# A feed-forward stage in which the two products alternate pair by pair

### Which function is being tuned?

```
x = attention(q, k, v, a)              # gated linear attention, 4 x 8 heads, 768 steps
x = moe(x)                             # 3072 tokens, each to one of 8 experts or passed on
h = x @ w_in                           # [3072, 384] @ [384, 2048]
sp = np.where(h > 20.0, h, np.log1p(np.exp(np.minimum(h, 20.0))))
g = h * np.tanh(sp)
out = g @ w_out                        # [3072, 2048] @ [2048, 384]
```

### What does the change do?

The first product of one pair and the second product of another alternate on TensorE, in an order written out in full; the second product runs pair by pair into four output accumulators that stay in PSUM through the group. Two pair buffers instead of three are left for the first product (`HELD` names each pair's buffer, `BEFORE` the pair whose gate has to be done first), and the next group's turned tokens use the second one. Gated blocks live in four rotating buffers. ScalarE writes every high part and GpSimd every low part; ScalarE and VectorE take one pair from its first exponential to its high part before the next. The inputs are double buffered, the loops unrolled.

```diff
@@ -1196,156 +1196,164 @@
...
+    TB, GB = 4, 4
...
+    x_hi = [sb(f"x_hi{i}", [P, KD, T], F32R) for i in range(2)]
+    x_lo = [sb(f"x_lo{i}", [P, KD, T], F32R) for i in range(2)]
...
+    g_hi = [sb(f"g_hi{i}", [P, 2, T], F32R) for i in range(GB)]
+    g_lo = [sb(f"g_lo{i}", [P, 2, T], F32R) for i in range(GB)]
...
+    pairs = [ps[:, 0:2], ps[:, 2:4]]
+    HELD = (0, 1, 0, 1, 0, 0, 1, 0)
+    BEFORE = (None, None, 0, 1, 2, 4, None, 5)
+    psH = [pairs[b] for b in HELD]
+    psT = [ps[:, 2], ps[:, 3], ps[:, 2], ps[:, 3]]
+    psT0 = [ps[:, 2], ps[:, 3], ps[:, 0], ps[:, 1]]
+    psO = [ps[:, 4 + tt] for tt in range(GT)]
...
+    def spent(n):
+
+        i, j = divmod(n, NP)
+        return (o_sum, i * GT + GT) if j == NP - 1 else (used, i * (NP - 1) + j + 1)
...
+            def first_exp(i, j):
+                n = i * NP + j
+                if n >= TB:
+                    act.wait_ge(lo_ok, n - TB + 1)
+                for f in range(2):
+                    act.wait_ge(h_sum, 2 * n + f + 1)
+                    act.activation(tb[j % TB][:, f], psH[j][:, f], ACT.Exp).then_inc(e_ok, 1)
...
+            def high(i, j):
+                n = i * NP + j
+                act.wait_ge(g_ok, 2 * n + 2)
+                if n >= GB:
+                    act.wait_ge(*spent(n - GB))
+                act.activation(g_hi[j % GB][:], tb[j % TB][:], ACT.Copy).then_inc(hi_ok, 1)
...
+            x_high(0, range(GT))
+            for i in range(NG):
+                for j in range(NP):
+                    if i and j == 1:
+                        result(i - 1, (0, 1))
+                    first_exp(i, j)
+                    if i and j == 1:
+                        result(i - 1, (2, 3))
+                    if i + 1 < NG and j == 4:
+                        x_high(i + 1, (0, 1))
+                    if i + 1 < NG and j == 7:
+                        x_high(i + 1, (2, 3))
+                    log(i, j)
+                    second_exp(i, j)
+                    high(i, j)
+            result(NG - 1, range(GT))
...
+            def square(i, j):
+                n, t = i * NP + j, tb[j % TB]
+                dve.wait_ge(e_ok, 2 * n + 2)
...
+            def gate(i, j):
+                n, t = i * NP + j, tb[j % TB]
+                dve.wait_ge(u_ok, n + 1)
+                for f in range(2):
+                    dve.scalar_tensor_tensor(t[:, f], t[:, f], 1.0, psH[j][:, f], ALU.subtract, ALU.mult)\
+                       .then_inc(g_ok, 1)
...
+            x_low(0, range(GT))
+            for i in range(NG):
+                for j in range(NP):
+                    square(i, j)
+                    if i + 1 < NG and j == 4:
+                        x_low(i + 1, (0, 1))
+                    if i + 1 < NG and j == 7:
+                        x_low(i + 1, (2, 3))
+                    gate(i, j)
...
-                for j in range(NP - 1):
+                n = i * NP + j
+                pool.wait_ge(hi_ok, n + 1)
+                if n >= GB:
+                    pool.wait_ge(*spent(n - GB))
+                pool.tensor_tensor(g_lo[j % GB][:], tb[j % TB][:], g_hi[j % GB][:].bitcast(F32), ALU.subtract)\
+                   .then_inc(lo_ok, 1)
+
+            for i in range(NG):
+                for j in range(NP):
                     low(i, j)
...
+            def turn(i, tts):
+                for tt in tts:
+                    if i:
+                        pe.wait_ge(g_ok, (i - 1) * 2 * NP + (7 if tt < 2 else 13) + tt % 2)
+                    pe.wait_ge(x_in[tt], i * 16 + 16)
...
+            def first(i, j):
+                if j == 0:
+                    pe.wait_ge(xlo_ok, i * GT + GT)
+                for f in range(2):
+                    if j == 0 and i:
+                        pe.wait_ge(g_ok, (i - 1) * 2 * NP + 2 * (NP - 1) + f + 1)
+                    if j == 6 and i + 1 < NG:
+                        pe.wait_ge(xlo_ok, (i + 1) * GT + f + 1)
+                    if BEFORE[j] is not None:
+                        pe.wait_ge(g_ok, i * 2 * NP + 2 * BEFORE[j] + f + 1)
+                    cols = slice((2 * j + f) * P, (2 * j + f + 1) * P)
...
+                    mm.then_inc(h_sum, 1)
+
+            def second(i, j):
+                pe.wait_ge(lo_ok, i * NP + j + 1)
+                for tt in range(GT):
+                    if i and j == 0:
...
+                        mm = product(psO[tt][:, 0:DM], (g_hi[j % GB][:, f, cols], g_lo[j % GB][:, f, cols]),
+                                     (wo_hi[:, 2 * j + f], wo_lo[:, 2 * j + f]), j == 0 and f == 0, j == NP - 1 and f == 1)
+                    if j == NP - 1:
...
+                    elif tt == GT - 1:
+                        mm.then_inc(used, 1)
+
+            turn(0, range(GT))
+            for i in range(NG):
+                more = i + 1 < NG
+                first(i, 0)
+                first(i, 1)
+                if i:
+                    second(i - 1, 7)
+                first(i, 2)
+                second(i, 0)
+                first(i, 3)
+                second(i, 1)
+                first(i, 4)
+                if more:
+                    turn(i + 1, (0, 1))
+                second(i, 2)
+                second(i, 3)
+                first(i, 5)
+                first(i, 6)
+                second(i, 4)
+                first(i, 7)
+                if more:
+                    turn(i + 1, (2, 3))
+                second(i, 5)
+                second(i, 6)
+            second(NG - 1, 7)
...
```

More of the change, by code:

```diff
@@ L1198, in feed_forward @@
     NP = KF2 // 2
-    HB, TB = 3, 4
+    TB, GB = 4, 4
     xg = sb("xg2", [P, GT, DM])
-    x_hi = sb("x_hi", [P, KD, T], F32R)
-    x_lo = sb("x_lo", [P, KD, T], F32R)
+    x_hi = [sb(f"x_hi{i}", [P, KD, T], F32R) for i in range(2)]
+    x_lo = [sb(f"x_lo{i}", [P, KD, T], F32R) for i in range(2)]
     tb = [sb(f"tb{i}", [P, 2, T]) for i in range(TB)]
-    g_hi = sb("g_hi", [P, KF2, T], F32R)
-    g_lo = sb("g_lo", [P, KF2, T], F32R)
+    g_hi = [sb(f"g_hi{i}", [P, 2, T], F32R) for i in range(GB)]
+    g_lo = [sb(f"g_lo{i}", [P, 2, T], F32R) for i in range(GB)]
     ob = sb("ob", [P, GT, DM])
     ps = ctx.enter_context(nc.psum_tensor("ps_ffn", [P, 8, 512], F32))
-    psH = [ps[:, 2 * b:2 * b + 2] for b in range(HB)]
-    psT = [ps[:, b] for b in (4, 5, 0, 1)]
-    psO = [ps[:, 6], ps[:, 7]]
+    pairs = [ps[:, 0:2], ps[:, 2:4]]
[5 more added lines that the diff above has]
+    psO = [ps[:, 4 + tt] for tt in range(GT)]
     (wi_hi, wo_hi), (wi_lo, wo_lo) = loads.hi, loads.lo
@@ L1213, in feed_forward @@
     wo_hi, wo_lo = (w.rearrange("p (k f) -> p k f", k=KF2) for w in (wo_hi, wo_lo))
-    x_in = sem("x2_in"); turned = sem("x2_turned"); xhi_ok = sem("x2_hi_ok"); xlo_ok = sem("x2_lo_ok")
+    x_in = [sem(f"x2_in{tt}") for tt in range(GT)]
+    turned = sem("x2_turned"); xhi_ok = sem("x2_hi_ok"); xlo_ok = sem("x2_lo_ok")
     h_sum = sem("h2_sum"); e_ok = sem("exp_ok"); cl = sem("clamped"); n_ok = sem("n_ok"); ln_ok = sem("ln_ok")
-    u_ok = sem("u_ok"); g_ok = sem("gated"); hi_even = sem("g_hi_even"); hi_odd = sem("g_hi_odd")
-    lo_ok = sem("g_lo_ok"); lo_last = sem("g_lo_last")
+    u_ok = sem("u_ok"); g_ok = sem("gated"); hi_ok = sem("g_hi_ok"); lo_ok = sem("g_lo_ok"); used = sem("g_used")
     o_sum = sem("o_sum"); o_ok = sem("o_ok"); out_stored = sem("out_stored")
-    ticks = {e: sem(f"ticks_f_{e}") for e in ("sp", "pe", "pool")}
+    def spent(n):
+        i, j = divmod(n, NP)
+        return (o_sum, i * GT + GT) if j == NP - 1 else (used, i * (NP - 1) + j + 1)
     with nc.Block() as block:
@@ L1223, in _, with load @@
         def _(sp):
-            sp.dma_start(xg[:], tokens(x_all)[:, 0:GT]).then_inc(x_in, 16)
+            def load(i):
+                for tt in range(GT):
+                    if i:
+                        sp.wait_ge(turned, (i - 1) * GT + tt + 1)
+                    n = i * GT + tt
+                    sp.dma_start(xg[:, tt:tt + 1], tokens(x_all)[:, n:n + 1]).then_inc(x_in[tt], 16)
             def store(i):
                 for tt in range(GT):
[L1228 to L1235, removed]
+                    n = i * GT + tt
+                    sp.wait_ge(o_ok, n + 1)
+                    sp.dma_start(tokens(out)[:, n:n + 1], ob[:, tt:tt + 1]).then_inc(out_stored, 16)
+            load(0)
+            for i in range(NG):
+                if i + 1 < NG:
+                    load(i + 1)
+                if i:
+                    store(i - 1)
             store(NG - 1)
             sp.wait_ge(out_stored, NT * 16)
[L1239 to L1247, removed]
-                for j in range(NP - 1):
-                    low(i, j)
         @block.scalar
@@ L1253, in _, with x_high @@
             act.preload_act_table_set(LOG_EXP)
[L1255 to L1258, removed]
-            def first_exp(i, j):
[L1261 to L1264, removed]
+            def x_high(i, tts):
+                for tt in tts:
+                    act.wait_ge(turned, i * GT + tt + 1)
```

(108 more changed lines are left out.)

### Where does the old version spend its time?

The page is one execution under the profiler, slowest core; times in us unless marked ns, Lnnn a source line. Parts: engine busy times, 40 slices in busy tenths (PEclk is TensorE's granted clock), DMA queues, the critical chain, the costliest instruction groups (busy, mean ns, idle before and its releaser), DMA issues. The chain is left out here.

```text
span 1055.7 us, 14915 instructions
## 1 busy us (share of the span) xinstructions
PE 901.6 (85%) x5358; PEld 766.9 (73%) x5359; DVE 534.7 (51%) x636; ACT 402.0 (38%) x504; POOL 313.2 (30%) x236
## 2 busy tenths in 40 slices
PE   0169699999997835999999489999989989989988
PEld 0015499999997315878787377978968969869778
DVE  6958455656563562111111058268087185383581
ACT  6687633334442610101111046165164262452460
POOL 8760244444442412122222113024032032040140
PEclk9999699999998966999999899999999999999999
DMA  9000112323222441254453100010100100100000
GB/s 383 20 0 0 31 49 72 127 74 106 92 73 81 211 193 61 101 198 164 153 188 121 60 30 1 23 38 0 60 0 15 45 0 15 45 0 22 8 1 30
DMA packets 22767, 76.27 MB, mean 72 GB/s; under 512 B 2418, under 2 KB 14708, under 8 KB 19412
## 3 DMA queue, kind: packets, MB, share of 16 engines
q1 hardware_dynamic: 20564, 69.23, 18.1%
q0 software_dynamic: 2176, 6.69, 2.0%
HBM read 63.32 MB, written 12.59 MB: 72 GB/s over the span
## 5 line engine op out<-in xcount | busy, mean ns | idle before, releaser
L1245 POOL TENSOR_TENSOR g_lo<-tb,g_hi 128x1024 fp32r<-128x1024 f32 x42 | 104.6, 2490 | 329.9 <-ACT g_hi L1276 316.8
L1355 PE MATMUL ps_ffn<-x_hi,w_ffn_hi 128*128 128x512 f32 x288 | 116.5, 404 | 27.5 <-DVE tb L1325 26.4
L1355 PE MATMUL ps_ffn<-w_ffn_hi,g_hi 128*128 128x384 f32 x384 | 129.3, 337 | 0.0
L1357 PE MATMUL ps_ffn<-w_ffn_hi,g_lo 128*128 128x384 f32 x384 | 128.4, 334 | 0.0
L1356 PE MATMUL ps_ffn<-w_ffn_lo,g_hi 128*128 128x384 f32 x384 | 128.3, 334 | 0.0
L1315 DVE TENSOR_SCALAR tb<-tb 128x1024 f32<-128x1024 f32 x48 | 39.8, 829 | 162.9 <-ACT tb L1264 162.9
L1357 PE MATMUL ps_ffn<-x_hi,w_ffn_lo 128*128 128x512 f32 x288 | 114.9, 399 | 0.0
L1356 PE MATMUL ps_ffn<-x_lo,w_ffn_hi 128*128 128x512 f32 x288 | 114.6, 398 | 0.0
L1175 PEld LDWEIGHTS ps_moe<-xT,w_expert 128*128 128x128 f32 x768 | 90.8, 197 | 6.5 <-issue 2.5
L1175 PE MATMUL ps_moe<-xT,w_expert 128*128 128x128 f32 x768 | 91.0, 280 | 2.1 <-issue 2.1
L1125 ACT ACTIVATE hid<-ps_moe 128x512 f32<-128x512 f32 x32 | 19.1, 597 | 185.9 <-PE ps_moe L1175 155.7
(11 more groups left out here) (188 smaller groups left out, 1685.2 us busy)
## 6 DMA issues: line engine op xcount, KB each, us to landing
w_expert<-w_in SPq DMA_DIRECT2D x16, 1536.0 KB, 9.8
qk<-qk_in SPq DMA_DIRECT2D x24, 384.0 KB, 3.2
cos<-a_re_in SPq DMA_DIRECT2D x4, 1152.0 KB, 12.1
sin<-a_im_in SPq DMA_DIRECT2D x4, 1152.0 KB, 14.4
v<-v_in SPq DMA_DIRECT2D x24, 192.0 KB, 3.1
x_all<-x_sb SPq DMA_DIRECT2D x4, 1152.0 KB, 5.5
xg<-x_all SPq DMA_DIRECT2D x6, 768.0 KB, 4.6
out<-ob SPq DMA_DIRECT2D x24, 192.0 KB, 1.9
```

Source lines behind the costliest of these rows:

```text
L1245: pool.tensor_tensor(g_lo[:, 2 * j:2 * j + 2], tb[j % TB][:], g_hi[:, 2 * j:2 * j + 2].bitcast(F32), ALU.subtract).then_inc(lo_ok, 1)
L1355: pe.matmul(out_ap, l_hi, r_hi, start=start, stop=False)
L1357: return pe.matmul(out_ap, l_lo, r_hi, start=False, stop=stop)
```

### What were the times without the change?

| what | value |
|---|---|
| time, median of 3 | 1057.28 us (1057.22 to 1057.72) |
| span of the profiled execution | 1055.7 us |
| TensorE busy over the span | 901.6 us (85%) |
| VectorE, ScalarE, GpSimd busy over the span | 534.7, 402.0, 313.2 us |
| feed-forward, first matmul to last result | 611.1 to 1053.3 us |
| matmuls of the first product | 864, starts 0.23 us apart at the full clock |
| matmuls of the second product | 1152, starts 0.17 us apart at the full clock |
| idle TensorE waiting for the gate (page, first product) | 26.4 us in all |

### What was expected?

The serial chain, 9.07 us a pair against TensorE's 8.45, was taken as the limit. First gate 621, pairs 426, first products 16, half clock 5 to 10, tail 8: near 1076, less overlaps; predicted 1074 us, range 1048 to 1097.

### What happened to the run time?

The edit cost 2.2% of the run time.

| | before | after |
|---|---|---|
| time, median | 1057.25 us (4 runs) | 1080.64 us (4 runs, 1074.86 to 1082.52) |
| ratio | | 1.0218, 95% interval 1.0178 to 1.0257 |
| span of the profiled execution | 1055.7 us | 1073.1 us (that run took 1074.86 us) |
| feed-forward, first matmul to last result | 442.2 us (611.1 to 1053.3) | 466.1 us (604.7 to 1070.8) |

The kernel became 2.2% slower (1.8 to 2.6%). The stage that was changed is 23.9 us longer in the trace; that it also begins 6.4 us earlier comes from the stages ahead, which the diff does not touch.

The account below looks back on a forecast made before the run.

Parts of the forecast that it names:

- The limit of the gain: Feed-forward stage: TensorE's matmuls and turns fill about 405 of 442 us, so the change can give back at most some 35 us.
- The hold by GpSimd: Next pair's clamp on VectorE waits for the end of GpSimd's low part, which takes 2.41 us, 2.58 from high part's end.
- The length of a step from one high part to the next: Chain of ScalarE, VectorE and GpSimd: one pair costs 9.07 us against TensorE's 8.45, over 47 pairs 426 us.
- The pairs whose first product has to wait for the gate just before: Pairs 5 and 0 wait for the previous gate, then their own first product: 1.2 and 1.7 us each, 16 in all.
- the half clock: TensorE's idle stretches may bring a lower clock, some 2 us a group, 5 to 10 us in all.
- Start and tail: Ends of the stage: first gate done near 621; high, low, last second product and result at the end take 8 us.
- The end of the sum: Stage's end: the terms added up put it near 1076 us in place of 1053, less some for overlaps.
- overlaps counted twice: Whole sum: an unspecified amount taken off the end near 1076 us; the predicted time was 1074 us.
- The way to the other side: GpSimd hardly delays the clamp, chain under 8 us a pair, TensorE limits at 8.45: about 1030 us; faster given 0.2.

### Why the forecast of a slower kernel was right, and what in its sum was off

The main cause: in the changed kernel each pair of hidden blocks goes through ScalarE, VectorE and GpSimd as one serial chain, 8.88 us a pair, while TensorE needs about 8.45 us a pair. TensorE, which set the time before, waits for the chain now, and the feed-forward stage takes 466.1 us instead of 442.2. The chain is that long because ScalarE takes the next pair's first exponentials only after the high part of the pair before, just when GpSimd starts the low part, and the clamp behind those exponentials does not finish until GpSimd has. With the same work and only the first exponentials moved ahead of the high part, the kernel took 1022.21 us instead of 1080.64, and less than the 1057.25 before the change. The 47 steps from pair to pair take 444.1 us, where TensorE at 8.45 us would need 397: 20 us of the difference is 8.88 against 8.45 us, and 26.8 us is what the eleven steps into pairs 5 and 0 take beyond 8.88, because their first product has to wait for the gate just before. With the low part on VectorE these eleven steps were as long as in the changed kernel, most others fell to 7.72 us, and that was enough to make the kernel faster than it was before the change.

Point by point:

- The limit of the gain. The prediction said that TensorE's matmuls and turns are 405 of the stage's 442 us, so that at most some 35 us could be won. The bound held: with the exponentials ahead of the high part the stage took 416.2 us (601.9 to 1018.1), 26.0 less than before the change. The kernel as a whole was 35 us faster, but some 9 us of that lie ahead of the stage, which began at 601.9 instead of 611.1 us in the profiled runs, so that the agreement with 35 is chance. Running the two products pair by pair is sound; what the change did to the other engines' order ate its gain and more.
- The hold by GpSimd. It was read from a cast that lasted 1.81 us beside GpSimd's low part and ended 0.55 us after it. The clamp does the same: 2.0 us in the median, and its end lies 0.55 us behind GpSimd's. With the low part put on VectorE the clamp took 0.69 us and the step 7.72 us, and the kernel took 1042.19 us. With the low part done twice on GpSimd 36 steps were longer by 2.04 us each, and the kernel took 1149.31 us. So in these steps GpSimd's time is on the chain.
- The length of a step from one high part to the next, forecast at 9.07 us and measured at 8.88. The clamp behind GpSimd's end needs 0.55 and not 0.69 us, and GpSimd starts nearer to the high part's end (0.08 us, not 0.17). Over 47 steps that is 9 us too much.
- The pairs whose first product has to wait for the gate just before (pairs 5 and 0). Forecast: 16 us for the wait itself, and 5 to 10 us for the half clock. Measured: 26.8 us for both together over 11 steps. TensorE idled 27.8 us for gates ahead of the turns; after one such idle stretch of 3.2 us the granted clock fell to 0.50 (the 1.2 GHz level) and was back at 0.99 some 4 us later, so that TensorE came late to the first product. With the turns put behind a second product the kernel took 1070.23 us and these steps 9.4 us less in all. Seven of the eleven then took 10.0 us, 1.1 more than 8.88, which puts the wait itself at about 12 us (an estimate, 11 times 1.1) and leaves about 15 to TensorE's lateness.
- Start and tail. From the first matmul to the first gate's end the prediction had about 10 us and from the last gate to the end 8; measured were 12.0 and 10.1.
- The end of the sum. Added up, its terms (621, 426, 16, 5 to 10, and 8) give 1076 to 1081 us for the stage's end, of which the prediction kept the lower, 23 us later than before; the stage turned out 23.9 us longer. That agreement owes something to chance: the steps and the wait for the late first products were 9 and about 4 us too long in the forecast, and start, tail and TensorE's lateness too short. The prediction then took several us off for overlaps counted twice and said 1074, 17 us above the time before. That deduction had nothing behind it: the forecast terms make a stage of 465 to 470 us, and 466.1 was measured. Without it the forecast would have been 1080 to 1085 us, and 1080.64 was measured. The profiled run took 1074.86 us, close to the 1074 predicted, because its stage began 6.4 us earlier than the one before, which the prediction says nothing of.
- The way to the other side, that GpSimd hardly delays the clamp and a pair stays under 8 us, did not occur, but its condition was the right one: with the low part on VectorE, and so without the hold, the step did fall to 7.72 us, and the kernel became faster than before (0.987 of its time, interval 0.9821 to 0.9918).

Of the four runs of the changed kernel the profiled one was the fastest (1074.86 us, the others 1079.55 to 1082.52). What the slower ones lost is not shown: the steps into pairs 5 and 0 vary within one run from 10.29 to 12.82 us, the beginning of the stage lies between 601.9 and 611.1 us in the six profiled runs of the kernels told of here, and of these four runs only the profiled one has a trace.

### What carries over to other kernels?

When work is interleaved on the busiest engine, the other engines' order has to be laid out anew as well: add up one turn of their chain, from the end of an operation to the end of the same one for the next block, and compare it with the busiest engine's time for a block (here 8.88 against 8.45 us, with every engine but TensorE busy half of the time or less). Then add the turns that break the pattern (here the eleven into pairs 5 and 0), because they cost as much again. An operation that is on no path itself can lie on the chain by what it keeps from finishing; often it needs no faster engine but a place in which nothing short waits behind it (here 58 us for two operations of ScalarE in the other order).

### What did the runs show of the hardware?

- VectorE and GpSimd exclude each other here, and who is first is not held. GpSimd's low part (2.40 us) made the clamp last 2.03 us instead of 0.69; with the square already running, it was GpSimd that lasted 3.23 us. The gate, which reads one operand from PSUM, was not held (1.28 us beside GpSimd's operation before the change). The Trainium skill, "SBUF — State Buffer", section "Who interferes with whom", states that the two share a pair of SBUF ports as an exclusive lock, that whoever issues first has it for the whole instruction, and that a VectorE operation with at most one SBUF input outside the modes with two ports does not contend. The lengths above agree with the second and, for the gate, with the third; the ports and the modes themselves are seen in no run, so that the clamp, which has one SBUF input and was held, runs in such a mode is what that rule implies, not something that was measured.
- Not expected: between two GpSimd operations issued one behind the other (0.08 us apart) the waiting clamp got its turn, 0.55 us, and the second GpSimd operation lasted 2.67 instead of 2.40 us. So two operations in a row held VectorE 2.04 us longer than one, less than the 2.4 us of the second. A clamp that became ready only while the second operation ran (at 662.87, the operation had begun at 661.81) waited for its end.
- TensorE's granted clock was still 1.00 while it idled from 866.9 to 870.1 us, and fell only behind it: 0.66 in the mean from 870 to 872 us, 0.50 from 872 to 874, and 0.99 again from 874. The idle stretch was paid for again by the work after it.
